# Expert products in three-term precision: the terms with the low half of the rows moved behind all others

### What does this kernel compute?

```python
def _moe2_ref(x, w_gate, w1, w2):          # x 2304 x 512, E = 8, F = 1024
    logits = x @ w_gate
    expert_idx = np.argmax(logits, axis=1)
    ...
    gate_w = probs[np.arange(N), expert_idx]
    for e in range(E):
        mask = expert_idx == e
        xe = x[mask]
        h = np.maximum(xe @ w1[e], 0.0)
        ye = h @ w2[e]
        out[mask] = gate_w[mask, None] * ye
```

### What was edited?

ScalarE makes the rounded copy ahead of the whole one, for the tokens and for the hidden rows. In each product the two terms with the high rows come first, over all steps and both banks; the term with the low rows follows. TensorE waits for the rounded copy before a product and for the low half only before the last term.

```diff
             def x_copy(t):
                 act.wait_ge(x2_turned, t + 1)
+                act.copy(xgT_hi[:, :], oB[:, :]).then_inc(x2_copied, 1)
                 act.copy(xgT[:, :], oB[:, :]).then_inc(x2_copied, 1)
-                act.copy(xgT_hi[:, :], oB[:, :]).then_inc(x2_copied, 1)
...
                 act.wait_ge(h2_turned, t + 1)
+                act.copy(h2T_hi[:, :], tB[:, :]).then_inc(h2_copied, 1)
                 act.copy(h2T[:, :], tB[:, :]).then_inc(h2_copied, 1)
-                act.copy(h2T_hi[:, :], tB[:, :]).then_inc(h2_copied, 1)
...
             def turn_x(t):
                 pe.wait_ge(x_in[t % XG], 16 * (t // XG + 1))
                 if t >= 1:
-                    pe.wait_ge(x2_low, t)
+                    pe.wait_ge(x2_copied, 2 * t)
...
-            def product(bank, turned, steps, at, stride):
-
-                hi, lo = turned
-                n = 0
-                for f in range(steps):
-                    for rows, w in ((hi, e_hi), (hi, e_lo), (lo, e_hi)):
-                        ins = pe.matmul(bank, rows[:, f * P:(f + 1) * P], w[:, ds(at + f * stride, 512)],
-                                        start=n == 0, stop=n == 3 * steps - 1)
-                        n += 1
+            def product(banks, hi, lo, low, done, steps, at, stride):
+
+                for c, bank in enumerate(banks):
+                    for f in range(steps):
+                        for n, w in enumerate((e_hi, e_lo)):
+                            pe.matmul(bank, hi[:, f * P:(f + 1) * P], w[:, ds(at + c * 512 + f * stride, 512)],
+                                      start=f == 0 and n == 0, stop=False)
+                pe.wait_ge(low, done)
+                for c, bank in enumerate(banks):
+                    for f in range(steps):
+                        ins = pe.matmul(bank, lo[:, f * P:(f + 1) * P], e_hi[:, ds(at + c * 512 + f * stride, 512)],
+                                        start=False, stop=f == steps - 1)
                 return ins
...
             def product_y(t, at):
-                pe.wait_ge(h2_low, t + 1)
+                pe.wait_ge(h2_copied, 2 * t + 1)
                 if t >= 1:
                     pe.wait_ge(y2_copied, t)
-                product(mB[:, 0, :], (h2T_hi, h2T_lo), KF1, at + W1_SIZE, DM).then_inc(y2_done, 1)
+                product([mB[:, 0, :]], h2T_hi, h2T_lo, h2_low, t + 1, KF1, at + W1_SIZE, DM).then_inc(y2_done, 1)
...
                 pe.wait_ge(w_ready, e + 1)
-                pe.wait_ge(x2_low, t + 1)
+                pe.wait_ge(x2_copied, 2 * t + 1)
                 if t >= 1:
                     pe.wait_ge(h_copied, t)
-                for c in range(2):
-                    ins = product(sB[:, c, :], (xgT_hi, xgT_lo), KD, at + c * 512, F1)
-                ins.then_inc(h_done, 1)
+                product([sB[:, 0, :], sB[:, 1, :]], xgT_hi, xgT_lo, x2_low, t + 1, KD, at, F1).then_inc(h_done, 1)
```

### Where does the old version spend its time?

How to read it: one execution, slowest core, us unless ns; L and a number is a source line. 1 busy time by engine, 2 the same in 40 slices (tenths; PEclk the granted TensorE clock), 3 DMA queues, 4 the chain that set the end, 5 groups by cost and what they waited for, 6 DMA issues and landing times.

```text
span 1451.7 us, 26412 instructions
## 1 busy us (share of the span) xinstructions
PE 1298.3 (89%) x8176; PEld 1177.0 (81%) x8176; DVE 895.0 (62%) x2031; ACT 673.7 (46%) x1520; POOL 839.5 (58%) x672
## 2 busy tenths in 40 slices
PE   4777778999999999999999999999937899898897
PEld 3766768989988998998998997979836777777785
DVE  5999999898788788878879882000370432244400
ACT  3665656655556566555565653212102333232332
POOL 3888887676666676566666653101225655566632
PEclk9887789999999999999999999999958999999999
DMA  3112202022012111211212002123404134434000
GB/s 92 40 42 69 59 17 69 9 61 70 26 41 65 43 37 49 66 33 53 72 27 79 28 12 66 39 81 140 163 21 164 47 136 152 154 142 155 27 16 10
DMA packets 132560, 97.01 MB, mean 67 GB/s; under 512 B 61821, under 2 KB 115069, under 8 KB 132416
## 3 DMA queue, kind: packets, MB, share of 16 engines
q1 hardware_dynamic: 125728, 79.20, 18.1%
q0 software_dynamic: 4000, 11.28, 2.2%
q10 hardware_dynamic: 2688, 4.72, 1.1%
HBM read 85.74 MB, written 11.27 MB: 67 GB/s over the span
## 4 chain that ended last, share of the span: by engine, by line
PE 64%; issue 13%; POOL 11%; POOLq 5%; DVE 3%; ACT 2%; DMA 0%; SPq 0%; ACTq 0%; DVEq 0%
PE mB L1080 19%; PE mB L1092 11%; PE sB L1217 7%; PE mB L1217 7%; PE oB L1143 7%; PE sB L1124 5%; PE tB L1163 3%; POOL keep L526 3%; POOL h2T_lo L625 3%; POOLq L525 2%; POOLq L510 2%; POOL score L532 1%; POOL w_lo L565 1%; DVE top L696 1%; PE tB L1250 1%
## 5 line engine op out<-in xcount | busy, mean ns | idle before, releaser
L532 POOL TENSOR_TENSOR score<-score,keep 128x576 f32<-128x576 f32 x144 | 184.9, 1284 | 213.3 <-ACT score L933 212.7
L696 DVE MAX8 top<-work 128x8 f32<-128x576 f32 x432 | 304.9, 747 | 1.0 <-issue 0.9
L526 POOL TENSOR_SCALAR keep<-score,top 128x576 bf16<-128x576 f32 x144 | 252.8, 1756 | 38.3 <-issue 26.3
L1080 PE MATMUL mB<-x_hi,w_hi 128*128 128x288 f32 x768 | 234.7, 306 | 9.1 <-DVE x_lo L717 9.1
L1080 PE MATMUL mB<-x_lo,w_hi 128*128 128x288 f32 x768 | 228.5, 297 | 0.0
L1080 PE MATMUL mB<-x_hi,w_lo 128*128 128x288 f32 x768 | 227.9, 297 | 0.0
L707 DVE MATCH_REPLACE8 work<-top,work 128x576 f32<-128x576 f32 x288 | 211.8, 743 | 0.0
L1092 PE MATMUL mB<-hT,wo 128*128 128x288 f32 x768 | 196.2, 408 | 1.9 <-ACT b_sb L947 1.0
L1143 PEld LDWEIGHTS oB<-vsb,pT 128*128 128x128 f32 x1440 | 187.0, 202 | 10.6 <-issue 5.7
L1143 PE MATMUL oB<-vsb,pT 128*128 128x65 f32 (+1 forms) x1440 | 189.8, 282 | 5.4 <-ACT xT L927 4.5
L751 DVE CAST e_hi<-e_raw 128x4096 fp32r<-128x4096 f32 x16 | 48.9, 3053 | 218.3 <-SPq L492 173.4
(11 more groups left out here) (146 smaller groups left out, 2551.8 us busy)
## 6 DMA issues: line engine op xcount, KB each, us to landing
e_raw<-in_moe_w_dram SPq DMA_DIRECT2D x16, 2048.0 KB, 12.3
wo<-in_moe_w_out_dram SPq DMA_DIRECT2D x32, 768.0 KB, 4.5
rows_dram<-yrow ACTq DMA_DIRECT2D x24, 192.0 KB, 2.0
qraw<-in_q_dram SPq DMA_DIRECT2D x32, 128.0 KB, 2.3
kraw<-in_k_dram SPq DMA_DIRECT2D x32, 128.0 KB, 2.5
vsb<-in_v_dram SPq DMA_DIRECT2D x32, 128.0 KB, 2.6
hT<-in_moe_w_a_dram SPq DMA_DIRECT2D x16, 192.0 KB, 2.6
hT<-in_moe_w_b_dram SPq DMA_DIRECT2D x16, 192.0 KB, 2.5
```

Source lines behind the costliest of these rows:

```text
L526: pool.tensor_scalar(keep[:, s % 2, :], score[:, s % RING, 0:S], top[:, s % RING, TOP_K - 1:TOP_K], None, ALU.is_ge).then_inc(kept, 1)
L532: pool.tensor_tensor(score[:, s % RING, 0:S], score[:, s % RING, 0:S], keep[:, s % 2, :], ALU.mult).then_inc(masked, 1)
L696: ins = dve.max(best8, src)
L1080: ins = pe.matmul(bank[:, 0:CH], ww[:, w, kk, at], x[:, kk, :], start=n == 0, stop=n == 3 * KD - 1)
```

### How long did it take before?

| | before |
| --- | --- |
| time, median of 3 runs | 1457.76 us (1456.23 to 1458.85) |
| profiled execution | 1453.51 us, span 1451.7 us |
| PE busy over the span | 1298.3 us (89%) |
| POOL h2T_lo subtraction, 25 times | 81.9 us, mean 3278 ns, median 2386 ns |
| POOL xgT_lo subtraction, 25 times | median 1284 ns |
| PE idle before sB with no releaser found, from 1085 us to the end | 2.9 us in the part to 1240 us, 8.0 us behind it |
| first sB product | starts at 1094.82 us behind 9.20 us idle, takes 7.41 us |
| splits of an expert's weights on DVE, from the second expert on | start at 1142.17, 1184.24, 1226.31, 1270.00, 1312.08 and 1343.53 us |

### What was expected?

The prediction put the loss in TensorE's waits for GpSimd's subtractions. Savings of 21 us at five splits, 4 at the sixth, 6 at the first tiles and 4 at the last product sum to 35 us: 1423 us, range 1414 to 1434.

### Faster or slower?

Faster: a run takes 2.3% less time than it did.

The changed kernel takes 1424.84 us (median of 4 runs, 1419.27 to 1425.82), the one before 1457.55 us beside it. The ratio is 0.9766, 95% interval 0.9738 to 0.9793: faster by 2.3%, 32.7 us.

What follows compares the result with a forecast made beforehand.

Steps and rivals of the forecast that it cites:

- GpSimd being slowed: Routed-expert stage: while VectorE splits the next expert's weights, the h2T_lo subtraction takes 6.11 us instead of about 2.39; TensorE waits.
- mB's wait: At a split, TensorE's 2.51 us wait for h2T_lo is covered whole by 16 matmuls, 3.65 us of work.
- the gain at a split: About 3.9 us saved at each of five splits, 1.6 us where the product ran 7.35 us: 21 us.
- the first two tiles: Start of the expert stage: about 6 us gained; two thirds of the first product fit into its 9.2 us wait.
- the last split and the last product: End of the expert stage: about 3.9 us at a split, and about 4 us at the 7.34 us last product.
- the expert with two tiles: The sixth split, where the split of the weights itself holds TensorE: about 4 us saved.
- The counter-case: Interleaving passes over the banks breaks the matmul pitch: 0.05 us on each of 1200 matmuls, 60 us, 1483 us; slower 0.02.

### Why was the prediction right, and where its sum was off?

The main cause is the place of the wait. With the wait put back ahead of the products, and everything else of the change kept, the kernel took 1457.23 us (ratio to the kernel before 0.9987, interval 0.9956 to 1.0017): all of the gain was gone, though the terms still came in the new order. What the change buys is that 16 of a product's 24 matmuls run while GpSimd still makes the low half. The low halves are xgT_lo (of the tokens, read by the product sB) and h2T_lo (of the hidden rows, read by the product mB).

**What is waited for.** The prediction put the loss on GpSimd being slowed while VectorE splits the next expert's weights into high and low halves. That holds. With the splits left out of the old kernel, no h2T_lo subtraction took over 2.39 us (up to 6.11 otherwise), and an expert of three tiles, from one split's start to the next, took 36.80 us, three times the 12.27 us of a tile without a stall, instead of 42.07. The changed kernel takes 38.27: it wins back 3.80 of the 5.27 us that a split costs. The remaining 1.5 us are mostly the wait of 1.18 us for xgT_lo before the low terms.

**How GpSimd is slowed.** In the changed kernel a subtraction issued at 1217.14 us ends 2.27 us after VectorE's e_lo operation ends at 1221.05, and alone it takes 2.39. VectorE's next copy, issued at 1221.08, ends 2.15 us after that subtraction, and alone it takes 2.30. The gather issued at 1226.68 ends 0.91 us after the next e_lo, and alone it takes 1.04. So an instruction of one engine waits here until one of the other has ended. The Trainium skill, "SBUF — State Buffer", section "SBUF: two separate sides", says that VectorE and GpSimd share one pair of ports under an exclusive lock, which an operation that takes it holds for the whole instruction. The trace agrees with that.

**Both waits had to move.** The prediction said that mB's wait would be covered and sB's be cut to about 1.3 us, and reckoned the gain at a split from the end of xgT_lo, with 8 matmuls behind it instead of 24. That was right: 3.8 us saved at each of three experts of three tiles, 5.4 at the one where sB had run at the lower clock (7.35 us instead of 5.74), against 3.9 and 5.5 forecast. The two waits are not worth their own idle times. With only the h2T_lo wait late the kernel took 1459.13 us, no gain: GpSimd's chain (h2T_lo, scatter, gather, xgT_lo, in this order) lets sB start where it did, TensorE stands 5.10 us in one piece, and the first 5.7 us of the product behind that run at a granted clock of 0.66, a mean of the two levels of 1.2 and 2.4 GHz. With only the xgT_lo wait late it took 1436.78 us. In the expert stage of the profiles the one loses 3.3 us and the other gains 16.2, and both together gain 30.1.

**The ends.** Forecast 6 us for the first two tiles; 6.4 us came, counted from one profile of each kernel (with the waits put back this part took 1.9 us more than in the old kernel's profile). For the last split and the last product 7.9 us were forecast; 7.2 came in the changed kernel's profile. In a run with ScalarE's copies in the old order that last stretch was 4.3 us shorter still. There the product before the last split ran at a granted clock of 1.00 and not 0.69, behind the same wait of 2.87 us, and GpSimd's subtraction got in ahead of VectorE's split. Why the clock held there, by the copies or by chance, is open.

**The step that was off.** About 4 us were forecast for the expert with two tiles, where the weights' split holds TensorE. Nothing came: 31.79 us from its split to the next, against 31.45 before. The step missed what the next split itself waits for. The weights for it are loaded only when a split has ended. In the four profiles where it waited for that load, it started 15.61 to 16.16 us after the split before had ended; with 15.6 us for a split that is a floor of 31.2 to 31.8 us, and the old kernel's 31.45 lay there already. TensorE itself gained 2.2 us: it now releases the place of the weights 29.2 us behind the split's start, and not 31.4. But this is at 1320.1 us and the next split starts at 1322.66, as the events and the timeline of the changed kernel say:

```profile
L492 SPq EVENT_SEMAPHORE  x6: 17/17/17, 1137.7 to 1320.1; - x6
```

(line 492 is the release; count, ns, first and last start). With a quarter of that load the stretch fell to 29.29 us. So about 2.5 us of the gain went into this wait. The other 1.8 us or so that were missing are mostly the clock: about 4 us could come only with sB at the higher clock, but it took 7.37 us at this split, with a granted clock of 0.69 in its first 5.5 us, behind the wait of 2.9 us for the split weights. A better clock alone would not have helped: in the run with ScalarE's copies in the old order sB took 5.74 us and the place was free at 1317.1 us, and the next split still started only when its load had landed, at 1320.97 (31.47 us).

The late split costs once more behind it: the low terms of sB then wait 3.65 us for xgT_lo and take 3.36 us; with the short load they waited 1.17 and took 2.11.

**The two sums.** Forecast 35 us; the expert stage gave 30.1 us in the profiles, the medians 32.7. Of the shortfall in the stage 4.3 us are the expert with two tiles (4 forecast, -0.3 measured). The profiled execution of the old kernel took 1453.51 us, 4.0 less than its median, and 19 later runs of it spread from 1451.81 to 1465.37; so it is in part luck that the medians came within 2 us of the forecast. The counter-case, a slower matmul pitch in the new order, did not occur: 16 matmuls take 3.64 us, 0.228 us each, as before.

### What carries over to other kernels?

When a product is a sum of terms whose operands become ready at different times, order the terms by readiness and wait for each operand at the first term that reads it; but follow the producer's whole chain first, since moving one of two waits on the same slow engine may only lengthen the other. Here the wait that stands first in that chain, moved alone, gave nothing, and the last one, moved alone, about half of the gain. Reckon the gain from the time at which the late operand arrives, by the work that still follows it, not by the idle time ahead of it. Then look at the loop that runs beside (here split, load, split): once TensorE is faster, its period can become the floor, as it did here at the expert with two tiles.

### What did the runs show of the hardware that was not expected?

One long wait was dearer than two short ones of about the same sum. At a split the old kernel waited 2.51 and 2.22 us; the one with only the h2T_lo wait late waited 5.10 us in one piece, and its three-tile stretches were 43.58 to 44.22 us against 42.07 or 42.08 us in three of the four before. The product behind it ran at a granted clock of 0.66 in its first 5.7 us, and took 7.5 instead of 5.5 us. The length of the wait alone does not settle it: behind 2.87 us the same product took 5.74 us in one run (granted clock 1.00) and 7.37 in another (0.69 at first).

Which of the two engines gets in first moves time between them: at the last split a subtraction that started 0.95 us ahead of the weights' copy took 2.39 us and the copy 3.58 us instead of 2.30.

GpSimd and VectorE do not take strict turns. At the changed kernel's last split a scatter issued at 1327.37 us, which takes 1.04 us alone, ended at 1333.94: it sat behind the rest of one VectorE operation and the whole of the next copy, which took its 2.29 us as if alone.
